# Reordering VectorE and GpSimd work beside the products: S4's low part, token sums of x, layer 1's preparation

### What is the reference?

```python
def reference(**kwargs):
    attn_out = _attn_ref(**attn_kwargs)        # chunked attention, 8x8 heads, 576 tokens, chunks of 64
    x = transpose of attn_out to (4608, 512)
    x = _moe_ref(x=x, **moe_kwargs)            # (silu(x @ w_gate) * (x @ w_val)) @ w_out, d_ff 1536
    return _moe2_ref(x=x, **moe2_kwargs)       # RMS norm, then the same with other weights
```

### What was edited?

The low part of S4 moves on VectorE from step 5, behind val1 and the division, to step 4 of the same block, ahead of centring and division. For the first pair, the four token sums of x go from GpSimd (blocks 10 and 11 of tile 0) to VectorE (blocks 8 and 9), and the high and low parts of x that follow are made earlier. For the other pairs the sums on GpSimd move from steps (9, 6), (10, 1), (10, 3), (10, 5) to (10, 3), (10, 4), (10, 6), (11, 1), and VectorE's low parts of x are spread over one step more. The first pieces of layer 1's weights are prepared in blocks 0, 2, 4, 6 and 8 instead of 0 to 4, with their own steps changed. In layer 1's tile 0 the wait for all of acc moves from ahead of the first down block to its second column, and the loads of two pieces are issued before the last stores of tile 0.

```diff
@@ prep_steps
-            n, e = divmod(k - ODD_LOADS[1] - 1, 2)
-            at = (2, 8, 10, 11, 12)
+            m, e = divmod(k - ODD_LOADS[1] - 1, 2)
+            n, at = 2 * m, (2, 7, 8, 9, 11)
@@ sync, tile 0
-                for k in (2 * f, 2 * f + 1):
-                    store_prep(k)
                 if f == FC - 1:
                     for k in ODD_LOADS:
                         load_prep(k)
+                for k in (2 * f, 2 * f + 1):
+                    store_prep(k)
@@ tensor, odd_down_block and layer 1's tile 0
                 for dc in range(KC):
+                    if layer and f == 0 and dc == 1:
+                        pe.wait_ge(acc_done, 6 * BLOCKS)
...
                 if f == 1:
-                    pe.wait_ge(acc_done, 6 * BLOCKS)
                     pe.wait_ge(xraw_done, ALL_UNITS - UNITS)
@@ vector
+            def first_x_sum(nth):
+                t = lambda half, c: xraw[:, half, 2 * c:2 * c + 2, :]
+                if nth == 1:
+                    dve.wait_ge(xraw_done, 2 * UNITS)
+                    dve.wait_ge(pv_done, EARLY)
+                    dve.tensor_tensor(xt[1], t(1, 0), t(1, 1), ALU.add).then_inc(x_sums, 1)
+                elif nth == 2:
+                    dve.wait_ge(x_sums, 1)
+                    dve.tensor_tensor(xt[2], xt[1], t(0, 0), ALU.subtract).then_inc(x_sums, 1)
+                elif nth == 3:
+                    dve.wait_ge(x_sums, 1)
+                    dve.tensor_tensor(t(1, 0), t(0, 0), t(1, 0), ALU.subtract).then_inc(x_sums, 1)
+                else:
+                    dve.wait_ge(x_sums, 2)
+                    dve.tensor_tensor(xt[5], t(0, 1), xt[2], ALU.subtract).then_inc(x_sums, 1)
...
-                for j in {10: (0,), 11: (1, 2)}.get(f, ()):
+                for nth in {8: (1, 2), 9: (3, 4)}.get(f, ()):
+                    first_x_sum(nth)
+                for j in {9: (0,), 10: (1, 2), 11: (3, 4)}.get(f, ()):
                     split_x_lo(0, j)
...
+                    if h_now and i == 4:
+                        split_h_lo(g, "S4")
                     for u in unit_steps(n, i, 1):
                         center(u)
                     for u in unit_steps(n, i, 5):
                         divide(u)
-                    if h_now and i == 5:
-                        split_h_lo(g, "S4")
...
-                    for j in {0: (3,), 1: (4,), 2: (5,), 3: (6,)}.get(i, ()) if n == 0 else ():
+                    for j in {0: (5,), 1: (6,)}.get(i, ()) if n == 0 else ():
                         split_x_lo(0, j)
-                    for j in {1: (0,), 2: (1,), 3: (2, 3), 4: (4,), 5: (5,)}.get(i, ()) if f == FC - 1 and q < ALL_PAIRS - 1 else ():
+                    for j in {1: (0,), 2: (1,), 3: (2,), 4: (3,), 5: (4,), 6: (5,)}.get(i, ()) if f == FC - 1 and q < ALL_PAIRS - 1 else ():
                         split_x_lo(q + 1, j)
@@ scalar, tile 0 and block 0
-                if f == FC - 1:
-                    split_x_hi(0, 1)
-                    split_x_hi(0, 2)
...
+                for j in {9: (0, 1), 10: (3, 4)}.get(f, ()):
+                    split_x_hi(0, j)
...
-                for j in {9: (0,), 11: (3, 4)}.get(f, ()):
+                for j in {9: (2,), 11: ODD_X[0]}.get(f, ()):
                     split_x_hi(0, j)
...
-                    if n == 0 and i in (0, 1):
-                        split_x_hi(0, ODD_X[0][i])
@@ gpsimd
-                for nth in {10: (1, 2), 11: (3, 4)}.get(f, ()):
-                    x_sum(0, nth)
...
-                    if q < ALL_PAIRS - 1 and (f, i) in ((9, 6), (10, 1), (10, 3), (10, 5)):
-                        x_sum(q + 1, {6: 1, 1: 2, 3: 3, 5: 4}[i])
+                    if q < ALL_PAIRS - 1 and (f, i) in ((10, 3), (10, 4), (10, 6), (11, 1)):
+                        x_sum(q + 1, {3: 1, 4: 2, 6: 3, 1: 4}[i])
```

### What does the profiler show before the change?

How to read it: one execution, slowest core, us unless ns; L and a number is a source line. 1 busy time by engine, 2 the same in 40 slices (tenths; PEclk the granted TensorE clock), 3 DMA queues, 4 the chain that set the end, 5 groups by cost and what they waited for, 6 DMA issues and landing times.

```text
span 1735.7 us, 26850 instructions
## 1 busy us (share of the span) xinstructions
PE 1674.5 (96%) x9379; PEld 1355.9 (78%) x9379; DVE 1193.2 (69%) x1656; ACT 863.0 (50%) x1435; POOL 945.4 (54%) x802
## 2 busy tenths in 40 slices
PE   7998899999999999999999999999999999999999
PEld 5776677777777877788777887788778877888787
DVE  6655676787668677777887678767876687676611
ACT  6664656456655666545444544444444444444311
POOL 5667663555556545667774776455555555533200
PEclk9999999999999999999999999999999999999999
DMA  8999885599876987799877986765576556655762
GB/s 293 372 365 352 289 283 193 191 332 326 295 273 237 372 305 266 239 338 320 281 262 255 315 279 209 256 216 196 177 262 216 191 191 236 219 191 191 243 227 82
DMA packets 261733, 448.46 MB, mean 258 GB/s; under 512 B 14176, under 2 KB 124768, under 8 KB 260448
## 3 DMA queue, kind: packets, MB, share of 16 engines
q1 hardware_dynamic: 261600, 446.75, 74.5%
HBM read 352.32 MB, written 94.37 MB: 257 GB/s over the span
## 4 chain that ended last, share of the span: by engine, by line
PE 45%; DVE 4%; issue 2%; ACT 0%; DVEq 0%
PE up_b L681 11%; PE up_e L681 7%; PE up_a L681 7%; PE dn_b L712 6%; PE dn_e L712 4%; PE dn_a L712 4%; PE up_e L722 2%; PE up_a L722 2%; DVE acc L931 1%; DVE h_sum L899 1%; DVE h_lo L915 1%; PE att L742 0%; PE dn_b L742 0%; PE dn_e L742 0%; PE dn_a L742 0%
## 5 line engine op out<-in xcount | busy, mean ns | idle before, releaser
L681 PE MATMUL up_b<-x_hi,wu 128*128 128x512 f32 x1152 | 403.8, 391 | 4.8 <-DVE h_odd L882 4.8
L681 PE MATMUL up_e<-x_hi,wu 128*128 128x512 f32 x768 | 276.3, 400 | 6.3 <-DVE x_lo L872 6.3
L681 PE MATMUL up_a<-x_hi,wu 128*128 128x512 f32 x768 | 267.7, 389 | 0.0
L681 PEld LDWEIGHTS up_b<-x_hi,wu 128*128 128x128 f32 x1152 | 216.8, 188 | 54.3 <-DVE h_odd L882 7.7
L931 DVE TENSOR_TENSOR acc<-dn_b,acc 128x512 f32<-128x512 f32 x256 | 175.9, 687 | 102.5 <-PE dn_b L712 101.5
L712 PE MATMUL dn_b<-h_hi,wd 128*128 128x512 f32 x576 | 225.6, 392 | 2.1 <-DVE h_lo L915 1.9
L681 PE MATMUL up_b<-x_lo,wu 128*128 128x512 f32 x576 | 224.7, 390 | 0.0
L1165 ACT ACTIVATE gate<-up_b 128x512 f32<-128x512 f32 x96 | 57.5, 599 | 320.8 <-PE up_b L681 320.8
L931 DVE TENSOR_TENSOR acc<-dn_e,acc 128x512 f32<-128x512 f32 x176 | 120.9, 687 | 127.2 <-PE dn_e L712 126.8
L681 PEld LDWEIGHTS up_e<-x_hi,wu 128*128 128x128 f32 x768 | 145.4, 189 | 39.1 <-issue 6.7
L712 PE MATMUL dn_e<-h_hi,wd 128*128 128x512 f32 x384 | 151.8, 395 | 20.9 <-DVE h_lo L915 20.2
(11 more groups left out here) (242 smaller groups left out, 3555.7 us busy)
## 6 DMA issues: line engine op xcount, KB each, us to landing
wu<-wu_kept SPq DMA_DIRECT2D x96, 1024.0 KB, 5.7
wu<-wu_kept SPq DMA_DIRECT2D x96, 768.0 KB, 7.6
wd<-wd_kept SPq DMA_DIRECT2D x108, 512.0 KB, 4.9
wd<-wd_kept SPq DMA_DIRECT2D x96, 384.0 KB, 6.7
wu_kept<-prep SPq DMA_DIRECT2D x96, 256.0 KB, 4.8
wu_kept<-ow SPq DMA_DIRECT2D x12, 1024.0 KB, 6.4
wd_kept<-prep SPq DMA_DIRECT2D x48, 256.0 KB, 4.6
prep_raw<-wu_in SPq DMA_DIRECT2D x48, 256.0 KB, 6.9
```

The lines of the kernel that those rows point to most:

```text
L681: mm = pe.matmul(up_ps[BANK_OF[i]][:, :], wu[:, slot, c, wp, W_AT[i], :], (x_hi, x_lo)[xp][:, i, c, :], start=OPENS[i] and c == 0 and z == ...
```

### How fast was the old version?

| | |
|---|---|
| median of 3 runs | 1741.41 us (1737.67 to 1743.31) |
| profiled execution, its time | 1737.47 us |
| its span | 1735.7 us |
| TensorE busy | 1674.5 us, 96% |
| VectorE busy | 1193.2 us, 69% |
| ScalarE busy | 863.0 us, 50% |
| GpSimd busy | 945.4 us, 54% |
| granted TensorE clock, mean | 0.994 |

### What happened to the run time?

Change in run time: -1.5%.

The changed kernel takes 1714.9 us (1713.43 to 1715.92, four runs) against 1740.25 us before (four runs): ratio 0.9853, 95% interval 0.9834 to 0.9872, so about 25 us less. The span of the profiled execution went from 1735.7 to 1714.1 us, 21.6 us less.

What follows compares the result with a forecast made beforehand. TensorE, busy 96% of the span, was taken to bound the kernel, so only its idle time could be won. Terms -16 - 7 - 4 + 3 = -24 us took 1741.4 to 1717 us, range 1708 to 1731.

Steps and rivals of the forecast that it cites:

- S4, forecast 16 us: S4 down product waits on VectorE's low part, queued behind val1; moving it ahead takes 16 us off, val1 still in time.
- the forecast's own rows: VectorE before val1 of the even blocks: idle 29.3 us in 45; one low part takes 1031 ns.
- The end of tile 0, forecast 7 us: TensorE's 6.3 us wait for x's second low part, plus about 2 us slow clock; 5 + 2 = 7 us off.
- several us of slack: Tile 0: VectorE takes on four sums of 1024 columns, but TensorE's needs there have several us of slack.
- The low parts of x at pair ends, forecast 4 us: val2 waits 4.8 us in 7 waits behind two splits of x in one step; spreading them takes 4 us off.
- New waits, forecast 3 us: Moved splits ahead of the next pair's S1, and later layer-1 preparation shifting port contention, add 3 us.
- 0.8 us the forecast set down as noise: The removed 0.8 us in layer 1, counted as noise and left out of the sum.
- strongest other way of the forecast: Waits only change names (val1, S1), VectorE's sums hold up tile 0's products 2 to 3 us per block; 1749; slower 0.05.
- the two wrong terms of the pair ends: At pair ends: 4 us off for val2's waits behind splits of x, and 3 us added for new waits.

### Why was the prediction right in its sum and wrong in three of its terms?

S1 to S4 are the sums of h that the down products read, and val1 and val2 are the VectorE additions that complete the two value products of a block.

The forecast was 1717 us, 24 us less; measured were 1714.9, 25 us less. The main cause is the one forecast first: S4's low part no longer stands behind val1 and the division on VectorE. Moving it alone took the kernel before from 1739.12 to 1726.95 us, and putting it back alone took the changed kernel from 1714.9 to 1730.48 us: 12 to 16 us of the 25.

- **S4, forecast 16 us.** The place was right: VectorE had idle time ahead of val1 of the even blocks (29.3 us in 45 before, 8.0 after), the low part fits into it, and val1 did not come late. By the forecast's own rows it would not have fitted, 1.03 us of work into 0.65 us of idle time; it fitted because a low part takes 0.69 us when nothing disturbs it. In the old place it was disturbed: in nine of S4's twelve waits, 0.93 us each, it ran beside GpSimd's product of gate and h and took 1.78 us. At 0.69 us it would have ended before TensorE was free, so in these nine, about 8.4 us, the queue alone would not have made TensorE wait. That is an estimate from the rows; the run that moves the low part takes it from the queue and from GpSimd's product at once.
- **S4, how the size came out.** It came out near only because the forecast cut its row to 16 us. It read all 20.2 us of the row `dn_e <- h_lo` as S4, but two products, S1 and S4, write that bank by the same line. Only 12 of its 21 waits, 12.9 us, were S4's, all in the three pairs that have attention and so a division beside them; the rest were S1's. With S4's low part moved alone, 6.0 us in 8 waits stayed in the row, none of them S4's.
- **The end of tile 0, forecast 7 us** (TensorE waited there for the second low part of x, behind GpSimd's sums of x). This is the mis-sized term: net it is worth 3.5 us (1718.4 us with that part put back against 1714.9), or 2.0 us by the profiled spans. The wait itself gave what was forecast and more, 8.2 us by the starts of the blocks: 6.3 us of waiting, and the slow clock behind it. The failed step was that tile 0 had "several us of slack" for VectorE's sums. VectorE's own time was not the limit. Up products in tile 0 are paced by GpSimd, which sums the weights and then makes a low part of them, and five of these sums took 1.7 instead of 0.73 us, about 5 us more, while VectorE worked on x: blocks 8 to 10 took 5.4 us longer. With the sums of x back on GpSimd, the sums of weights there took 0.72 to 0.75 us again and the blocks lost 4.9 us. After one of the new gaps, 2.71 us, the clock was at half for 3.4 us of work; at the old wait TensorE had worked 3.5 us at half clock. So the clock's loss was moved and not saved.
- **The low parts of x at pair ends, forecast 4 us** (val2 waited behind two of them made in one step). The waits for val2 stayed (4.8 us before, 4.5 after), though the split in two steps does work: with GpSimd's sums for the later pairs at their old steps and the split kept, they were gone. GpSimd's last sum, moved into block 11, slowed VectorE's low parts of x there from 1.21 to 2.57 us on average and ate the room that the split had made.
- **New waits, forecast 3 us.** They came where forecast, ahead of the next pair's S1, seven times some 1.2 us, 8.6 us in all. The forecast blamed the moved splits and the later preparation; the cause is the same coincidence of GpSimd's last sum with the low parts of x, since with the sums put back, and the splits and the preparation left where they are, the waits went.
- **Not in the forecast's sum:** what the later GpSimd sums give in block 10, where the first two of them had run beside VectorE's work for S1 and S2. Putting them back cost 9.5 us there (2.4, 1.8, 2.1 and 1.8 us in pairs 3 to 6, 0.4 to 0.5 in pairs 0 to 2). The move gains that and pays 8.7 us in block 0 and 6.6 us in block 11, so that the kernel without it is faster by 4.8 us, 1710.12 us. The respread preparation goes with two shorter blocks in pair 0, 17.2 and 17.5 us with S4's low part moved alone and 16.4 in the traces that have both changes: about 2 us. These are the blocks in which TensorE, with S4's low part moved alone, waited 0.5 and 0.9 us for the division. That rests on a comparison of traces; it was not run alone. Neither was the later wait for acc in layer 1, whose 0.8 us the forecast set down as noise: from the first up product of the last block to its end, the kernel took 129.5 us in the two traces without this change and 128.8 in the four that have it, 0.7 us less.

So by the starts of the blocks the 21.6 us of the two traces are these: 1.6 less up to the end of the first pair's block 0, 15.8 less in blocks 1 to 9 of the pairs (S4 and the preparation), 11.1 less in block 10, 7.9 more in block 0 of the later pairs, 0.3 less in block 11, and 0.7 less at the end of layer 1, behind the last pair's block 10. The split's gain in block 11, 6.9 us, is there but hidden by GpSimd's last sum.

That the sum came out within 1 us is in part luck. With the measured sizes of its own four terms (S4 12 to 16 us, the end of tile 0 3.5, val2 nothing, new waits 8.6) it would have been 7 to 11 us less; block 10 and the preparation, which it did not hold, made up for most of the rest. Both parts of the strongest other way of the forecast happened, only smaller: waits came under a new name (S1) at the first block of a pair, though hardly at S4, and VectorE's sums did hold up tile 0's products, by way of GpSimd and by 4 to 5 us over three blocks.

Behind the two wrong terms of the pair ends, the loss in tile 0, and by the estimate above most of S4's waits, stands one mechanism. When a GpSimd sum and a VectorE sum or low part meet, the one that starts later gets on only when the other ends: in block 8 GpSimd's sum started at 126.97 us, VectorE's ended at 128.09, and GpSimd's ended at 128.69, 0.60 us later and so with most of its usual 0.73 us still ahead of it; the next pair of instructions did the same. In block 11 GpSimd's sum ended at 334.53 us and VectorE's low part, started at 332.18, ended at 335.61, 1.08 us later, near its usual 1.21. The Trainium skill says this on its page "SBUF — State Buffer", section "Who interferes with whom": a VectorE instruction with two SBUF inputs contends with a GpSimd instruction that reads SBUF, and the order of issue decides which of the two blocks. The trace agrees.

### To carry to other kernels

Before pricing a wait by its row, look which products share the line and the bank, and which of them the change can reach. Work that is put into an engine's idle time can cost more than its own duration, as VectorE's sums of x did in tile 0, where GpSimd paced TensorE; look at what runs beside it in the trace, on both sides, at the old place and at the new one. Where a change has several parts, put each back alone: here one part hid the gain of another, and leaving it out was faster than the whole.

### What did the runs show of the hardware?

VectorE and GpSimd instructions that met did not slow each other in proportion: the later one took its own time plus the rest of the other's, 3.43 instead of 1.21 us for one low part of x (1024 columns) on VectorE, 1.78 instead of 0.69 us for S4's low part (512 columns), and 1.72 instead of 0.73 us for a sum of 256 columns on GpSimd. The clock fell behind a shorter gap than the 6.3 us at the old end of tile 0 too: after TensorE's gap of 2.71 us in tile 0 of the changed kernel, the granted clock was 0.50 (1.2 of 2.4 GHz) for 3.4 us, and 9 matmuls ran in that time; in the next 3.4 us, at 1.00, 16 did. The windows view shows it (length, busy time of PE, PEld, DVE, ACT and POOL with the instructions, then granted clock, DMA share, GB/s).

```profile
134.90:138.30 3.40, 3.40 (x9) 2.64 (x9) 3.40 (x3) 2.04 (x3) 3.18 (x3) 0.50 0.96 283
138.30:141.70 3.40, 3.40 (x16) 2.78 (x16) 2.61 (x2) 3.13 (x4) 3.26 (x3) 1.00 1.00 357
```
